# The last head's second half weighted in two passes, its rows scaled at once by two engines and stored ahead of the choice of experts

## The chip, the cores and the metric

The kernel runs on one core of a Trainium2 chip. Times are device microseconds (us) of one execution, from start to end. TensorE does the matmuls (PE in the profile; its weight loads are PEld), VectorE (DVE), ScalarE (ACT) and GpSimd (POOL) do the rest, and SyncE (SP), ScalarE and GpSimd issue DMAs.

## The reference, cut to what matters

```python
# attention: q, k, v are (2, 8, 768, 64), proj is (64, 6)
q_bits = (einsum('bhsd,dk->bhsk', q, proj) > 0); k_bits likewise
mask = q_bucket[:, :, :, None] == k_bucket[:, :, None, :]      # 6 bits make a bucket
scores = where(mask, q @ k.T / 8, -1e9)
attn = exp(scores - max); attn /= attn.sum() + 1e-9
x = (attn @ v) as 1536 tokens x 512                            # 8 heads x 64
# choice of one expert of 8 per token, then its two layers
logits = x @ w_gate                                            # (1536, 8)
expert_idx = argmax(logits); gate = softmax(logits)[expert_idx]
y[token] = gate * (relu(x[token] @ w1[e]) @ w2[e])             # e = expert_idx[token]
# dense layers
h = y @ w_in; out = elu(h) @ w_out                             # 512 -> 2048 -> 512
```

## The kernel before, in words

It is one program with a hand-written instruction list for each engine; semaphores set the order between them. Matmuls of full precision are made of float32r parts: a value is split into a high part and the rest (hi and lo), and the products of the parts are added.

**Attention.** The 2 x 8 = 16 heads are worked off one after the other, each with six query tiles of 128 rows (units). A loop body covers two heads (12 slots, one for each unit); the first and the last body and a short rest, `body(PAIRS)` with five slots, are unrolled. In slot s TensorE makes the scores of unit s; VectorE finds the maximum, GpSimd makes scale and bias, ScalarE the exponentials (`probs`). Two slots later TensorE turns them (L637, bank `ps_t`), ScalarE moves the high part (`pt_hi`, L874), VectorE the low part (`pt_lo`, L1079), six key tiles in two halves; each low part counts `lo_moved` up by one, so a unit adds two. When three units of a head (a half, 384 query columns) are there, TensorE weights the values: for each of six key tiles one matmul with `pt_hi` and one with `pt_lo` of 384 columns into `ps_o` (L653, L654); the weights loaded into the array are the split values (`v2`, v_split). ScalarE moves the result to `o_sb` (L891). When both halves of a head are there, `finish_head` (L602) turns it with six f32 matmuls (one for a query tile, each recorded as two) into `ps_p`: 64 columns of the head's rows and 8 columns of its share of the gate logits. VectorE scales both by 1/sum (`inv`): `move_rows` (L1048, L1052) writes `logit_parts` and `x_rows`.

The rest `body(PAIRS)` finishes the last head (15): transposes of its units 4 and 5 in slots 0 and 1, the weighting of its second half in slots 2 and 3 (after all of its low parts), `finish_head` in slot 4.

**Choice of experts.** VectorE then adds the last head's logits (L1132), finds the best expert for every token (L1144 to L1150), and TensorE counts (L676, L678). VectorE works out the slot of each token (L1159 to L1167) and marks it against the slots of tiles 0, 1 and 2 (`is_slot`, L1172, 12 operations each); TensorE finds from these which token's row stands in each slot of the tile (`find_rows`, L688), VectorE makes `rows_of` (L1179), and GpSimd gathers the rows for the tile from `x_tokens` in DRAM into `x_direct` (L549) and scatters all tokens to `x_slots` (L553). `x_tokens` is written in three stores, the last one with head 15's 64 columns of tokens 768 to 1535, issued by ScalarE (L910) once VectorE has made them (L1154, behind the choice of the expert). ScalarE turns to the exponential (L908) and the early weights of expert 1 (L976) after that. SyncE's third and fourth loads of weights wait for the first step of the routing (`rt` 1).

**Experts and dense layers.** 19 tiles of 128 slots. TensorE turns the gathered tile (L714), ScalarE and VectorE split it (L918, L1206), then the tile's matmuls run (L700 to L702, 512 columns), with the weights that GpSimd splits in the meantime; then three blocks of dense layers. TensorE's order there is fixed by the program.

Of the kernel before, what the change touches and what calls it, by code (L numbers as in the profile page):

```python
# [13 lines left out]
P = 128  # L14
# [6 lines left out]
def attention_moe_mlp(nc, q, k, v, proj, w_gate, w1, w2, w_in, w_out, out):  # L21
# [65 lines left out]
    with ExitStack() as ctx:  # L87
# [141 lines left out]
        def sem(name):  # L229
            return ctx.enter_context(nc.semaphore(name))  # L230
# [7 lines left out]
        bits_made, gates_in, logits_moved = sem("bits_made"), sem("gates_in"), sem("logits_moved")  # L238
        split_v_hi, v_split = sem("split_v_hi"), sem("v_split")
        scale_ready, scored, max_found, bias_ready, exp_done = sem("scale_ready"), sem("scored"), sem("max_found"), sem("bias_ready"), sem("exp_done")  # L240
        guarded, inverted = sem("guarded"), sem("inverted")
        turned, hi_moved, lo_moved = sem("turned"), sem("hi_moved"), sem("lo_moved")
        weighted, o_moved, finished = sem("weighted"), sem("o_moved"), sem("finished")
        stage_in = [sem(f"stage_in{b}") for b in range(4)]
# [336 lines left out]
        def _(pe):  # L581
# [15 lines left out]
            def finish_head(hf):  # L597
# [5 lines left out]
                              start=True, stop=True)  # L603
                last.then_inc(finished, 1)

            def body(i):
                for s in slots_of(i):
                    n = i * SPP + s
                    j, u = s // QT, s % QT
                    h = i * 2 + j  # L610
                    if live(i, s, 0, UNITS):
                        if u == 0 and isinstance(i, int) and i == 0 and j == 0:
                            pe.wait_ge(first_copied, 4)
                            pe.wait_ge(first_moved, 3)
                        if u == 0:
                            pe.wait_ge(placed, h * 48 + 48)
                        if not (isinstance(i, int) and n < 2):
                            pe.wait_ge(exp_done, n - 1)
                        for half in range(2):
                            to = ps_s[:, 2 * (s % 2) + half, 0:HW]  # L620
                            cols = slice(half * HW, half * HW + HW)
                            mm(to, qk_lo[j][:, u * P:(u + 1) * P], key_hi[j][:, cols], start=True, stop=False)  # L622
                            last = mm(to, qk_hi[j][:, u * P:(u + 1) * P], key_lo[j][:, cols], start=False, stop=True)  # L623
                        last.then_inc(scored, 1)
                    if u == 1 and has_next(i, j):
                        pe.wait_ge(prep_moved, chunks_before(h) + u)
                        turn_qk(u, ps_p)
                    if u in (2, 3) and has_next(i, j):
                        pe.wait_ge(prep_moved, chunks_before(h) + u)
                        project(1 - j, u - 2, ps_p)  # L630
                    if live(i, s, 2, UNITS):
                        for half in range(2):
                            if not (isinstance(i, int) and n < 3):
                                pe.wait_ge(lo_moved, n * 2 - 6 + half + 1)
                            for t in range(HALF):
                                kt = half * HALF + t
                                last = nc.tensor.transpose(ps_t[:, half, t * P:(t + 1) * P], probs[:, (s - 2) % 4, kt * P:(kt + 1) * P], ident[:])  # L637
                            last.then_inc(turned, 1)
                    if u == 0 and has_next(i, j):
                        pe.wait_ge(raw_qk_in, (h + 2) * 32)  # L640
                        pe.wait_ge(prep_moved, chunks_before(h))
                        turn_qk(u, ps_p)
                    if live(i, s, 5, 2 * HEADS, 3) and (s - 5) % 3 < 2:
                        g, part = (s - 5) // 3, (s - 5) % 3
                        G = i * 4 + g
                        gb, jv = g % 2, g // 2 % 2
                        if part == 0:
                            pe.wait_ge(lo_moved, G * 6 + 6)
                            pe.wait_ge(v_split, i * 2 + g // 2 + 1)
                            if not (isinstance(i, int) and i == 0 and g == 0):  # L650
                                pe.wait_ge(o_moved, G)
                        for kt in range(part * HALF, (part + 1) * HALF):
                            mm(ps_o[:, 0:HW], v2[jv][:, kt].rearrange("p a d -> p (a d)"), pt_hi[gb][:, kt], start=kt == 0, stop=False)  # L653
                            last = mm(ps_o[:, 0:HW], v2[jv][:, kt].rearrange("p a d -> p (a d)"), pt_lo[gb][:, kt], start=False, stop=kt == QT - 1)  # L654
                        if part == 1:
                            last.then_inc(weighted, 1)
                    if u == FINISH_AT and has_last(i, j):
                        pe.wait_ge(prep_moved, chunks_before(h) + (4 if has_next(i, j) else 0))
                        finish_head(h - 1)

# [23 lines left out]
            def find_rows(k):  # L684
# [3 lines left out]
                    last = mm(found[k], is_slot[:, k, t], token_parts[:, t], start=t == 0, stop=t == TT - 1)  # L688
                last.then_inc(rows_found, 1)

            find_rows(0)
            find_rows(1)
            pe.wait_ge(rt_plan, 1)
# [154 lines left out]
        def _(act):  # L848
# [8 lines left out]
            def body(i):  # L857
                first = isinstance(i, int) and i == 0
                for s in slots_of(i):
# [18 lines left out]
                    if live(i, s, 0, UNITS):  # L878
                        c = slice(s % 4, s % 4 + 1)
                        act.wait_ge(bias_ready, n + 1)  # L880
                        if not (first and s < 4):
                            act.wait_ge(turned, n * 2 - 6)
                        a(probs[:, s % 4].rearrange("p (h c) -> p h c", h=2), ps_s[:, 2 * (s % 2):2 * (s % 2) + 2, 0:HW], ACT.Exp,  # L883
                          bias=stats[:, 2, c], scale=stats[:, 1, c], accum_out=sums[:, j, u:u + 1]).then_inc(exp_done, 1)
                    if live(i, s, 6, 2 * HEADS, 3) and (s - 6) % 3 == 0:
                        g = (s - 6) // 3
                        G = i * 4 + g
                        act.wait_ge(weighted, G + 1)
# [17 lines left out]

            act.wait_ge(rt, RT_SHIFTED)
            a(route[:, 3], route[:, 2], ACT.Exp).then_inc(rt_exp, 1)  # L908
            act.wait_ge(prep_moved, CHUNKS)
            act.dma_start(x_token_rows[:, QT:TT, DM - D:DM], x_rows[:, QT:TT, DM - D:DM]).then_inc(x_stored, 16)  # L910


            def load_xg(t):
# [62 lines left out]
                a(wh[:, EC * CH + c * CH:EC * CH + c * CH + CH], stages[c % 4].rearrange("p m f -> p (m f)"), ACT.Copy).then_inc(early_hi, 1)  # L976

            act.sem_inc(hid_moved, 1)
            act.wait_ge(weighted, HEADS * 2)
            for c in range(EC // 2):  # L980
                early_high(c)
            move_xg(0, 0)
# [45 lines left out]
        def _(dve):  # L1028
# [11 lines left out]
            def move_rows(i, hf):  # L1040
                dve.wait_ge(inverted, hf + 1)
                dve.wait_ge(finished, hf + 1)
                if not (isinstance(i, int) and (i == 0 or i == PAIRS)):
# [3 lines left out]
                scale = inv[:].rearrange("p (t o) -> p t o", o=1)  # L1047
                v_.tensor_tensor(logit_parts[:, ds(hf % H, 1), ds(hf // H * QT, QT), :].rearrange("p o t e -> p (o t) e"), made_rows[:, :, D:XR],  # L1048
                                 scale.to_broadcast([P, QT, E]), ALU.mult).then_inc(logits_moved, 1)
                if isinstance(i, int) and i == PAIRS:  # L1050
                    return
                v_.tensor_tensor(x_rows[:, ds(hf // H * QT, QT), ds(hf % H * D, D)], made_rows[:, :, 0:D],  # L1052
                                 scale.to_broadcast([P, QT, D]), ALU.mult).then_inc(prep_moved, 1)

            def body(i):
# [3 lines left out]
                for s in slots_of(i):  # L1059
# [23 lines left out]
                    if u == FINISH_AT and has_last(i, j):  # L1083
                        if isinstance(i, int) and i == PAIRS:
                            v_.memset(chosen[:, TT], 0.0)
                            v_.tensor_reduce(LG[:, QT:TT], logit_parts[:, 0:H - 1, QT:TT].rearrange("p h t e -> p t e h"), AX.X, ALU.add)
                        move_rows(i, h - 1)


            for q, (test, size) in enumerate(((ABOVE, 1.0), (NOT_ABOVE, 1.0), (NOT_ABOVE, -BIG), (ABOVE, -BIG))):  # L1090
# [37 lines left out]
                dve.wait_ge(rt, done[0])  # L1128

            dve.wait_ge(rt_const, 8)  # L1130
            dve.wait_ge(logits_moved, HEADS)
            step(v_.tensor_tensor(LG[:, QT:TT], LG[:, QT:TT], logit_parts[:, H - 1, QT:TT], ALU.add))  # L1132
            r = [route[:, n] for n in range(8)]
            te = [x.rearrange("p (t e) -> p t e", e=E) for x in r]
            et = [x.rearrange("p (e t) -> p e t", e=E) for x in r]
# [5 lines left out]
            def over_t(x):  # L1141
# [7 lines left out]
            step(v_.tensor_reduce(best, te[1], AX.X, ALU.max))  # L1149
            step(v_.tensor_tensor(chosen[:, 0:TT], over_e(best), over_t(ev[:]), ALU.is_equal))  # L1150
            assert done[0] == RT_CHOSEN

            dve.wait_ge(slots_clear, ST * 16)
            v_.tensor_tensor(x_rows[:, QT:TT, DM - D:DM], ps_p[:, 0:QT * XR].rearrange("p (t c) -> p t c", c=XR)[:, :, 0:D],  # L1154
                             inv[:].rearrange("p (t o) -> p t o", o=1).to_broadcast([P, QT, D]), ALU.mult).then_inc(prep_moved, 1)

            dve.wait_ge(rt_count, 1)
            ahead, counts = ps_o[:, 0:TT * E].rearrange("p (t e) -> p t e", e=E), ps_o[:, TT * E:(TT + 1) * E]
# [175 lines left out]
```

## Time and profile before

| | |
|---|---|
| median of 3 runs | 810.99 us (810.89 to 811.6) |
| profiled execution | 810.57 us, span 808.9 us |
| mean granted TensorE clock | 0.988 |
| PE busy in the span | 771.7 us (95%) |
| DVE, ACT, POOL busy | 52%, 42%, 45% |

The span is from the first to the last instruction of the profiled execution; times within it count from its start. The rest of its time lies around it. "Idle before, releaser" says how long an engine stood still ahead of an instruction and what ended that. The granted clock is TensorE's, as a share of full speed.

### The profile page before, as it was taken

Reading aid. Unit: us, or ns where it says so; the run is one execution under the profiler, and the core shown is the slowest. Engines: PE = TensorE matmul, PEld = TensorE weight load, DVE = VectorE, ACT = ScalarE, POOL = GpSimd, SP = SyncE. Lnnn points to the kernel's source line nnn. Section 1 sums busy time; section 2 is a strip of 40 time slices with the busy share of each in tenths; the row PEclk is TensorE's granted clock in tenths of the full one; section 3 lists DMA queues with packets and bytes.
Section 4 is the critical chain, followed back from the end, with each engine's and each line's share of the span. In section 5 each row is a group of like instructions: output and inputs, shape, how many; then the busy total and the mean of one; then the engine's idle time right before and its main releaser. Section 6 shows DMA issues by size and latency. Waiting matters only on the chain.

```text
span 808.9 us, 13956 instructions
## 1 busy us (share of the span) xinstructions
PE 771.7 (95%) x4117; PEld 662.0 (82%) x4118; DVE 418.9 (52%) x768; ACT 343.1 (42%) x688; POOL 360.4 (45%) x459
## 2 busy tenths in 40 slices
PE   5899999999999749999999999999999999999996
PEld 4799999989999637888888888888888888888885
DVE  5888888888888674212212222244433443343332
ACT  4877877787778534212122222222222322222221
POOL 3334443444335253999999999339000100010001
PEclk9999999999999959999999999999999999999999
DMA  6476484445544368666676766512000100010001
GB/s 157 120 207 173 118 213 119 111 121 132 145 118 147 133 188 246 208 204 196 195 206 192 251 193 186 183 53 92 13 14 14 52 1 1 1 52 1 1 0 53
DMA packets 73303, 97.24 MB, mean 120 GB/s; under 512 B 33264, under 2 KB 36080, under 8 KB 73264
## 3 DMA queue, kind: packets, MB, share of 16 engines
q1 hardware_dynamic: 62560, 76.37, 33.9%
q10 hardware_dynamic: 8544, 13.27, 5.0%
q0 software_dynamic: 2160, 7.09, 2.4%
q8 instruction: 24, 0.39, 0.2%
q14 instruction: 15, 0.12, 0.0%
HBM read 59.57 MB, written 19.44 MB: 98 GB/s over the span
## 4 chain that ended last, share of the span: by engine, by line
PE 81%; DMA 5%; DVE 4%; issue 3%; SPq 2%; ACT 2%; POOL 1%; DVEq 0%; POOLq 0%; ACTq 0%
PE ps_s L700 14%; PE ps_s L702 14%; PE ps_s L701 14%; PE ps_t L794 5%; PE ps_t L795 5%; PE ps_t L793 5%; PE ps_t L637 4%; DMA key_lo_mask<-query_lo_hi 3%; PE ps_s L622 3%; PE ps_s L623 2%; PE ps_o L653 2%; PE ps_o L654 2%; PE ps_p L602 2%; PE ps_t L729 2%; DMA query_lo_hi<-query_hi_mask 2%
## 5 line engine op out<-in xcount | busy, mean ns | idle before, releaser
L577 POOL DMA_INDIRECT out_dram<-out_sb,token_of x12 | 11.6, 969 | 229.0 <-ACT out_sb L955 226.3
L883 ACT ACTIVATE probs<-ps_s,stats 128x768 f32<-128x768 f32 x96 | 95.4, 994 | 42.1 <-POOL stats L471 41.5
L1066 DVE TENSOR_REDUCE stats<-ps_s 128x1 f32<-128x768 f32 x96 | 91.5, 953 | 17.8 <-PE ps_s L623 17.4
L1079 DVE TENSOR_TENSOR pt_lo<-ps_t,pt_hi 128x384 fp32r<-128x384 f32 x192 | 96.9, 546 | 6.3 <-ACT pt_hi L874 6.1
L874 ACT ACTIVATE pt_hi<-ps_t 128x384 fp32r<-128x384 f32 x192 | 83.6, 489 | 13.3 <-PE ps_t L637 12.7
L469 POOL TENSOR_SCALAR stats<-stats 128x1 f32<-128x1 f32 x96 | 21.1, 220 | 138.5 <-DVE stats L1066 138.4
L637 PE MATMUL ps_t<-ident,probs 128*128 128x128 f32 x576 | 79.8, 274 | 1.3 <-DVE pt_lo L1079 1.2
L964 ACT ACTIVATE elu_e<-elu_e 128x512 f32<-128x512 f32 x48 | 30.4, 633 | 112.9 <-DVE elu_e L1290 107.9
L522 POOL TENSOR_TENSOR w_lo<-stage,w_hi 128x1024 fp32r<-128x1024 f32 x32 | 77.5, 2422 | 0.0
L522 POOL TENSOR_TENSOR w_lo<-late_stage,w_hi 128x1024 fp32r<-128x1024 f32 x32 | 77.0, 2423 | 0.0
L700 PE MATMUL ps_s<-w_hi,gT_hi 128*128 128x512 f32 x192 | 75.6, 394 | 0.0
L795 PE MATMUL ps_t<-yT_hi,w_lo 128*128 128x512 f32 x192 | 75.0, 391 | 0.0
L794 PE MATMUL ps_t<-yT_lo,w_hi 128*128 128x512 f32 x192 | 75.0, 391 | 0.0
L793 PE MATMUL ps_t<-yT_hi,w_hi 128*128 128x512 f32 x192 | 75.0, 391 | 0.0
L701 PE MATMUL ps_s<-w_hi,gT_lo 128*128 128x512 f32 x192 | 74.8, 390 | 0.0
L702 PE MATMUL ps_s<-w_lo,gT_hi 128*128 128x512 f32 x192 | 74.8, 390 | 0.0
L622 PE MATMUL ps_s<-key_hi_hi,query_lo_hi 128*128 128x384 f32 x192 | 70.3, 366 | 4.4 <-DMA query_lo_hi<-query_hi_mask 2.1
L637 PEld LDWEIGHTS ps_t<-ident,probs 128*128 128x128 f32 x576 | 67.5, 141 | 7.0 <-DVE pt_lo L1079 3.5
L653 PE MATMUL ps_o<-pt_hi,v_split 128*128 128x384 f32 x192 | 69.7, 363 | 1.2 <-DVE pt_lo L1079 1.2
L1212 DVE TENSOR_TENSOR hidT_lo<-ps_t,hidT_hi 128x512 fp32r<-128x512 f32 x38 | 26.1, 686 | 83.6 <-ACT hidT_hi L929 83.6
L623 PE MATMUL ps_s<-key_lo_mask,query_hi_mask 128*128 128x384 f32 x192 | 65.8, 342 | 0.0
L654 PE MATMUL ps_o<-pt_lo,v_split 128*128 128x384 f32 x192 | 64.5, 336 | 0.0
(183 smaller groups left out, 1680.8 us busy)
## 6 DMA issues: line engine op xcount, KB each, us to landing
stage<-in_moe_w_dram SPq DMA_DIRECT2D x72, 256.0 KB, 3.2
late_stage<-in_moe_w_dram SPq DMA_DIRECT2D x56, 256.0 KB, 3.3
key_hi_hi<-query_hi_mask SPq DMA_DIRECT2D x30, 192.0 KB, 3.8
x_slots<-x_rows SPq DMA_DIRECT2D x19, 257.0 KB, 4.8
y_dense<-y_sb ACTq DMA_DIRECT2D x19, 256.5 KB, 3.8
xg<-x_slots ACTq DMA_DIRECT2D x16, 257.0 KB, 4.0
raw_qk<-in_q_dram SPq DMA_DIRECT2D x16, 192.0 KB, 3.2
raw_v<-in_v_dram SPq DMA_DIRECT2D x16, 192.0 KB, 2.8
```

The costliest lines, as they stand in the source:

```text
L522: g.tensor_tensor(wl[:, ds(at + c * CH, CH)], stages[c % 4].rearrange("p m f -> p (m f)"), wh[:, ds(at + c * CH, CH)].bitcast(F32), ALU.su ...
L622: mm(to, qk_lo[j][:, u * P:(u + 1) * P], key_hi[j][:, cols], start=True, stop=False)
L637: last = nc.tensor.transpose(ps_t[:, half, t * P:(t + 1) * P], probs[:, (s - 2) % 4, kt * P:(kt + 1) * P], ident[:])
L700: mm(to, x_hi, wh[:, w], start=start, stop=False)
L701: mm(to, x_lo, wh[:, w], start=False, stop=False)
L702: return mm(to, x_hi, wl[:, w], start=False, stop=stop)
L793: mm(ps_t[:, f % 2], wa, ya, start=k == 0, stop=False)
L794: mm(ps_t[:, f % 2], wa, yb, start=False, stop=False)
L795: last = mm(ps_t[:, f % 2], wb, ya, start=False, stop=k == KD - 1)
L883: a(probs[:, s % 4].rearrange("p (h c) -> p h c", h=2), ps_s[:, 2 * (s % 2):2 * (s % 2) + 2, 0:HW], ACT.Exp, bias=stats[:, 2, c], scale=st ...
L1066: v_.tensor_reduce(stats[:, 0, c], ps_s[:, 2 * (s % 2):2 * (s % 2) + 2, 0:HW], AX.XY, ALU.max).then_inc(max_found, 1)
L1079: v_.tensor_tensor(pt_lo[gb][where], ps_t[:, half, 0:HW].rearrange("p (t c) -> p t c", c=P), pt_hi[gb][where].bitcast(F32), ALU.subtract). ...
```

## The change

The last head's second half is weighted in two passes: query tiles 3 and 4 (256 columns, `ps_o`) as soon as their low parts are there, in slot 1, and query tile 5 (128 columns, `ps_s` bank 0) in slot 2. The f32 products of query tiles 0 to 2 stand behind the first pass, those of 3 and 4 behind the second, and that of 5 in slot 4; they go to three banks (`ps_p`, `ps_t` 1, `ps_t` 0). ScalarE moves the passes apart. VectorE scales the rows and logits of tiles 0 to 2; for tiles 3 to 5 it adds the logits with one fused operation each, and ScalarE scales the rows. ScalarE issues the last store of `x_tokens` right behind them, ahead of the exponential. TensorE waits for ScalarE's three copies (`last_rows`) before it reuses `ps_t`.

```diff
@@ TensorE, new functions
+            def weigh_last(cols, moved, to):
+                pe.wait_ge(lo_moved, (HEADS * 2 - 1) * 6 + moved)
+                pe.wait_ge(v_split, HEADS)
+                pe.wait_ge(o_moved, HEADS * 2 - 1)
+                for kt in range(QT):
+                    v_pair = v2[1][:, kt].rearrange("p a d -> p (a d)")
+                    mm(to, v_pair, pt_hi[1][:, kt, cols], start=kt == 0, stop=False)
+                    last = mm(to, v_pair, pt_lo[1][:, kt, cols], start=False, stop=kt == QT - 1)
+                last.then_inc(weighted, 1)
+
+            def finish_last(units, bank):
+                for u in units:
+                    last = mm(bank[:, u * XR:(u + 1) * XR], o_sb[:, u * P:(u + 1) * P], finish[:, H - 1, :], start=True, stop=True)
+                return last
@@ TensorE, body
-                    if live(i, s, 5, 2 * HEADS, 3) and (s - 5) % 3 < 2:
+                    if isinstance(i, int) and i == PAIRS and s == 1:
+                        weigh_last(slice(0, 2 * P), 4, ps_o[:, 0:2 * P])
+                        pe.wait_ge(prep_moved, CHUNKS - 1)
+                        finish_last(range(0, HALF), ps_p).then_inc(finished, 1)
+                    elif isinstance(i, int) and i == PAIRS and s == 2:
+                        weigh_last(slice(2 * P, HW), 6, ps_s[:, 0, 0:P])
+                        pe.wait_ge(o_moved, HEADS * 2)
+                        finish_last(range(HALF, QT - 1), ps_t[:, 1]).then_inc(finished, 1)
+                    elif isinstance(i, int) and i == PAIRS and s == FINISH_AT:
+                        pe.wait_ge(o_moved, HEADS * 2 + 1)
+                        finish_last([QT - 1], ps_t[:, 0]).then_inc(finished, 1)
+                    elif live(i, s, 5, 2 * HEADS, 3) and (s - 5) % 3 < 2 and not (isinstance(i, int) and i == PAIRS and s > 2):
...
+            pe.wait_ge(last_rows, HALF)
             find_rows(0)
@@ ScalarE, body
+                    if isinstance(i, int) and i == PAIRS and s == 2:
+                        act.wait_ge(weighted, HEADS * 2)
+                        a(o_sb[:, HW:HW + 2 * P], ps_o[:, 0:2 * P], ACT.Copy).then_inc(o_moved, 1)
+                        act.wait_ge(weighted, HEADS * 2 + 1)
+                        a(o_sb[:, HW + 2 * P:S], ps_s[:, 0, 0:P], ACT.Copy).then_inc(o_moved, 1)
+                        act.wait_ge(inverted, HEADS)
+                        act.wait_ge(slots_clear, ST * 16)
+                        act.wait_ge(logits_moved, HEADS + 1)
+                        for u in range(HALF, QT):
+                            if u == QT - 1:
+                                act.wait_ge(rt, 1)
+                            a(x_rows[:, QT + u, DM - D:DM], ps_t[:, u // (QT - 1) ^ 1, u * XR:u * XR + D], ACT.Copy,
+                              scale=inv[:, u:u + 1]).then_inc(last_rows, 1)
+                        act.wait_ge(last_rows, HALF)
+                        act.wait_ge(prep_moved, CHUNKS)
+                        act.dma_start(x_token_rows[:, QT:TT, DM - D:DM], x_rows[:, QT:TT, DM - D:DM]).then_inc(x_stored, 16)
...
             act.wait_ge(rt, RT_SHIFTED)
             a(route[:, 3], route[:, 2], ACT.Exp).then_inc(rt_exp, 1)
-            act.wait_ge(prep_moved, CHUNKS)
-            act.dma_start(x_token_rows[:, QT:TT, DM - D:DM], x_rows[:, QT:TT, DM - D:DM]).then_inc(x_stored, 16)
...
-            act.wait_ge(weighted, HEADS * 2)
+            act.wait_ge(weighted, HEADS * 2 + 1)
@@ VectorE, slot 4 of the rest
-                        move_rows(i, h - 1)
+                            dve.wait_ge(inverted, HEADS)
+                            dve.wait_ge(finished, HEADS)
+                            first_rows = ps_p[:, 0:HALF * XR].rearrange("p (t c) -> p t c", c=XR)
+                            scale = inv[:, 0:HALF].rearrange("p (t o) -> p t o", o=1)
+                            v_.tensor_tensor(logit_parts[:, H - 1, QT:QT + HALF], first_rows[:, :, D:XR], scale.to_broadcast([P, HALF, E]),
+                                             ALU.mult).then_inc(logits_moved, 1)
+                            v_.tensor_tensor(x_rows[:, QT:QT + HALF, DM - D:DM], first_rows[:, :, 0:D], scale.to_broadcast([P, HALF, D]),
+                                             ALU.mult).then_inc(prep_moved, 1)
+                            dve.wait_ge(logits_moved, HEADS)
+                            v_.tensor_tensor(LG[:, QT:QT + HALF], LG[:, QT:QT + HALF], logit_parts[:, H - 1, QT:QT + HALF], ALU.add)
+                        else:
+                            move_rows(i, h - 1)
@@ VectorE, routing
-            dve.wait_ge(logits_moved, HEADS)
-            step(v_.tensor_tensor(LG[:, QT:TT], LG[:, QT:TT], logit_parts[:, H - 1, QT:TT], ALU.add))
+            for u in range(HALF, QT):
+                dve.wait_ge(finished, HEADS + (2 if u == QT - 1 else 1))
+                last = v_.scalar_tensor_tensor(LG[:, QT + u], ps_t[:, u // (QT - 1) ^ 1, u * XR + D:(u + 1) * XR], inv[:, u:u + 1],
+                                               LG[:, QT + u], ALU.mult, ALU.add)
+                if u == QT - 2:
+                    last.then_inc(logits_moved, 1)
+            step(last)
...
-            dve.wait_ge(slots_clear, ST * 16)
-            v_.tensor_tensor(x_rows[:, QT:TT, DM - D:DM], ps_p[:, 0:QT * XR].rearrange("p (t c) -> p t c", c=XR)[:, :, 0:D],
-                             inv[:].rearrange("p (t o) -> p t o", o=1).to_broadcast([P, QT, D]), ALU.mult).then_inc(prep_moved, 1)
```

## Rows read from the trace of the kernel before

**Rows 1.** The page, chain that ended last, shares by engine.

```profile
PE 81%; DMA 5%; DVE 4%; issue 3%; SPq 2%; ACT 2%; POOL 1%; DVEq 0%; POOLq 0%; ACTq 0%
```

**Rows 2.** Windows: length, busy PE, PEld, DVE, ACT, POOL, clock, DMA, GB/s.

```profile
295.70:301.20 5.50, 5.50 (x18) 4.01 (x19) 3.92 (x13) 0.00 (x0) 4.59 (x4) 0.50 0.68 224
301.20:310.00 8.80, 8.80 (x55) 7.02 (x53) 4.20 (x6) 5.36 (x8) 6.97 (x7) 1.00 0.99 328
310.00:510.00 200.00, 199.87 (x980) 165.63 (x979) 52.44 (x94) 49.57 (x101) 187.50 (x113) 1.00 0.69 205
```

**Rows 3.** The chain in order of time: start, us, what.

```profile
281.27 0.26 DVE small L1144
...
284.13 0.18 DVE small L1164
...
285.20 2.05 DVE is_slot L1172 x12
...
290.51 2.22 DVE is_slot L1172 x12
...
293.09 0.97 PE ps_o L714 x4
...
295.70 0.79 PE ps_s L700
...
303.28 0.23 PE ps_s L700
```

**Rows 4.** Timeline, all engines: start, us, engine, line, operation, idle before.

```profile
274.33 0.31 PEld L637 LDWEIGHTS ps_t<-ident,probs 128*128 128x128 f32 x3 [0.15 <-DVE pt_lo L1079]
...
274.98 1.02 DVE L1079 TENSOR_TENSOR pt_lo<-ps_t,pt_hi 128x384 fp32r<-128x384 f32 x2 [0.70 <-ACT pt_hi L874]
...
276.06 0.45 PE L653 MATMUL ps_o<-pt_hi,v_split 128*128 128x384 f32 x1 [1.17 <-DVE pt_lo L1079]
...
276.34 0.33 PE L654 MATMUL ps_o<-pt_lo,v_split 128*128 128x384 f32 x1
...
278.07 0.34 PE L654 MATMUL ps_o<-pt_lo,v_split 128*128 128x384 f32 x1
278.44 0.49 ACT L891 ACTIVATE o_sb<-ps_o 128x384 f32<-128x384 f32 x1 [3.04 <-PE ps_o L654]
...
279.08 1.53 PE L602 MATMUL ps_p<-finish,o_sb 128*128 128x72 f32 x12 [0.67 <-ACT o_sb L891]
280.72 0.21 DVE L1048 TENSOR_TENSOR logit_parts<-ps_p,inv 128x48 f32<-128x48 f32 x1 [3.94 <-PE ps_p L602]
...
282.72 0.56 DVE L1154 TENSOR_TENSOR x_rows<-ps_p,inv 128x384 f32<-128x384 f32 x1
```

**Rows 5.** Timeline of TensorE, the products of head 14 and what follows.

```profile
267.80 1.53 PE L602 MATMUL ps_p<-finish,o_sb 128*128 128x72 f32 x12 [0.24 <-ACT o_sb L891]
269.13 0.42 PE L622 MATMUL ps_s<-key_hi_hi,query_lo_hi 128*128 128x384 f32 x1
```

**Rows 6.** Timeline of TensorE's weight loads, two float32r loads.

```profile
269.10 0.19 PEld L622 LDWEIGHTS ps_s<-key_hi_hi,query_lo_hi 128*128 128x128 f32 x1
269.21 0.19 PEld L623 LDWEIGHTS ps_s<-key_lo_mask,query_hi_mask 128*128 128x128 f32 x1
```

**Rows 7.** ScalarE's groups by form: busy us, mean ns, idle before.

```profile
L918 ACT ACTIVATE xgT_hi<-ps_o 128x512 fp32r<-128x512 f32 x1 | 0.6, 597 | 5.7 <-PE ps_o L714 5.7
L908 ACT ACTIVATE route<-route 128x96 f32<-128x96 f32 x1 | 0.3, 283 | 2.9 <-DVE route L1145 2.9
```

**Rows 8.** The last store of x_tokens by its line, and its landing.

```profile
L910 ACTq DMA_DIRECT2D x_tokens<-x_rows x1: 377/377/377, 283.3 to 283.3; - x1
...
DMA to landing us min/median/max: 4.7/4.7/4.7
```

**Rows 9.** Timeline of GpSimd, the first gather.

```profile
288.92 1.21 POOL L549 DMA_INDIRECT x_direct<-x_tokens,rows_of  x1 [13.02 <-DMA x_tokens<-x_rows]
```

**Rows 10.** DMA issues from 279 to 289: KB each, median us to landing.

```profile
x_direct<-x_tokens,rows_of POOLq DMA_INDIRECT x1, 3.5
```

More of the change, by code:

```diff
@@ L240, in attention_moe_mlp @@
         scale_ready, scored, max_found, bias_ready, exp_done = sem("scale_ready"), sem("scored"), sem("max_found"), sem("bias_ready"), sem("exp_done")
-        guarded, inverted = sem("guarded"), sem("inverted")
+        guarded, inverted, last_rows = sem("guarded"), sem("inverted"), sem("last_rows")
         turned, hi_moved, lo_moved = sem("turned"), sem("hi_moved"), sem("lo_moved")
@@ L656, in body @@
                             last.then_inc(weighted, 1)
-                    if u == FINISH_AT and has_last(i, j):
+                    if u == FINISH_AT and has_last(i, j) and not (isinstance(i, int) and i == PAIRS):
                         pe.wait_ge(prep_moved, chunks_before(h) + (4 if has_next(i, j) else 0))
@@ L884, in body @@
                           bias=stats[:, 2, c], scale=stats[:, 1, c], accum_out=sums[:, j, u:u + 1]).then_inc(exp_done, 1)
-                    if live(i, s, 6, 2 * HEADS, 3) and (s - 6) % 3 == 0:
+                    if isinstance(i, int) and i == PAIRS and s == 2:
[14 more added lines that the diff above has]
+                        act.dma_start(x_token_rows[:, QT:TT, DM - D:DM], x_rows[:, QT:TT, DM - D:DM]).then_inc(x_stored, 16)
+                    elif live(i, s, 6, 2 * HEADS, 3) and (s - 6) % 3 == 0 and not (isinstance(i, int) and i == PAIRS and s > 2):
                         g = (s - 6) // 3
@@ L1049, in move_rows @@
                                  scale.to_broadcast([P, QT, E]), ALU.mult).then_inc(logits_moved, 1)
-                if isinstance(i, int) and i == PAIRS:
-                    return
                 v_.tensor_tensor(x_rows[:, ds(hf // H * QT, QT), ds(hf % H * D, D)], made_rows[:, :, 0:D],
```

## The prediction

> **What bounds the kernel now.** I read the page's chain first. TensorE carries 81% of it [rows 1], so what delays TensorE's work delays the end. Next the windows: from tile 0 of the experts on TensorE does not stop; in the 200 us from 310 on it is busy for 199.87 [rows 2]. Each microsecond by which tile 0's first matmul (295.70) starts earlier should therefore leave at the end, unless the clock takes it back. The stretch ahead of it I read in the chain in order of time [rows 3]: from 281.27 on it is VectorE's list of small routing operations, two sets of twelve is_slot operations (2.05 and 2.22 us), then one turn of x_direct on TensorE and tile 0. VectorE hardly pauses there, and the list is the same before and after the change. So only one moment counts: when that list can begin, the 281.27 of the reduction at line 1144. The timeline ahead of it shows what it waits for [rows 4]: the last query tile's low parts (274.98 to 276.00), twelve matmuls of 384 columns (276.06 to 278.41), ScalarE's move of 384 columns (278.44), six f32 products with the identity and the gate weights, recorded as twelve (279.08), then two VectorE operations (280.72 to 281.27).
>
> **First pass of the weighting.** It needs query tiles 3 and 4 only, that is the low parts before those of 274.98. TensorE's last three transposes begin at 274.33 and their loads are done at 274.64 [rows 4]; the first pass stands right behind them. Its cost: twelve matmuls of 256 columns. 384 columns take (278.07 - 276.34)/10 = 0.173 us from start to start [rows 4], 512 take 0.23 (0.228 over many) [rows 3], so 0.055 per 128 columns and 0.118 for 256. The first gap of a run is 0.28 instead of 0.173 [rows 4]. So 0.28 + 11 x 0.118 = 1.58, until 276.22. Behind it come the three f32 products of query tiles 0 to 2, six records. Twelve took 269.13 - 267.80 = 1.33, so 0.111 each [rows 5], six 0.67, until 276.89. TensorE stood idle for 1.17 us at this place [rows 4]; that idle time is filled, and 0.83 beyond it is now on the path: the second pass starts at 276.89, not 276.06.
>
> **Second pass.** Twelve matmuls of 128 columns, of which the trace has none in this number format with a weight load each. By the columns alone it would be 0.118 - 0.055 = 0.063 apiece. But every matmul here loads 128 x 128 weights, and two such loads are nowhere closer than 269.10 and 269.21, 0.11 [rows 6], which is also the pace of the f32 products, whose 72 columns are too few to set it [rows 5]. Upper end: the load's own length, 0.19 [rows 6], or the 0.173 seen at 384 columns. I take 0.111, as two independent rows have it. First gap 0.21, ten more of 0.111: the last starts at 278.21 and ends 0.23 later (0.34 at 384 columns less 0.107 for 256 fewer columns), 278.44. So the weighting ends where it did (278.41), 0.03 later. The gain lies behind it.
>
> **Behind the weighting.** ScalarE's last move is 128 columns instead of 384. 512 take 0.597 and 384 0.49, so 0.107 per 128 and 0.28 for 128; the 96-element activation took 0.283 [rows 4, 7]. Gain 0.21. The move of the first 256 columns starts when the first pass has ended (276.4) and is over before 277. Of the f32 products, two tiles (3 and 4) run while ScalarE moves the last columns: 4 x 0.111 from 278.32 to 278.76, while that move and its semaphore need until 278.9. Only tile 5 stays behind it: from the first product to VectorE was 280.72 - 279.08 = 1.64 for twelve records; ten fewer at 0.111 make 0.53. Gain 1.11. VectorE needed 281.27 - 280.72 = 0.55 for two operations with a wait between them; now one fused operation of 8 elements per partition is left on the path, 0.20 by the 0.18 of line 1164 [rows 3]. Gain 0.35. Its two sisters for tiles 3 and 4 start at about 279.1 and are over when tile 5 arrives, at 279.4.
>
> **Work at no cost.** VectorE's share of the rows of tiles 0 to 2 (logits 0.2, rows of 192 elements 0.35, the sum 0.2) runs from 277.3 to 278.1, in the 3.94 us that it idled before 280.72 [rows 4]; without that cover it would cost its 0.75. The old x_rows operation (282.72, 0.56) stood in the shadow of the count matmuls [rows 4], so its removal gives nothing, 0.06 at most. ScalarE's three scaled copies of 64 elements (0.25 each, as the 96-element row [rows 7]) run from 279.3 to 280.1, then it issues the store. Behind them in its queue wait the exponential, which VectorE wants only behind the first is_slot set and the first gather's rows (some 7 us of cover; without it 0.3), and the early weights, which move forward too. TensorE's new wait for the copies stands ahead of the search for rows, 4 us later.
>
> **The moved store.** It is issued at about 280.1 instead of 283.3 and landed 4.7 later [rows 8]; that makes 284.8. The POOL's first gather (288.92 [rows 9]) needs the store and rows_of, which VectorE has at 287.88, a moment that moves to 286.24. It landed in 3.5 [rows 10], at 292.4, ahead of the turn of x_direct at 293.09 [rows 3]. So the gather was not on the path before, by 0.7 us, and moves at least as far as the turn does: the early store gives nothing by itself, but it keeps the gather from becoming the wait. The POOL's indirect transfers start some 1 us earlier against VectorE's list. The is_slot set took 2.05 in front of them and 2.22 among them [rows 3], so up to 0.17 may be lost; I take 0, since the second set lay among them already.
>
> **Sum.** -0.03 + 0.21 + 1.11 + 0.35 = 1.64 us earlier for the routing, and so for tile 0 (295.70 to 294.06) and the end. The profiled execution took 810.57 (span 808.9 and 1.67 around it); by the sum it becomes 808.93. Against the median of the runs, 810.99, which is 0.42 above the profiled one, it is 809.35. A change of 0.2% is 1.62 us, which is about what a measurement of this kernel can tell from none: the forecast lies just on that line.
>
> **A rule that gives another time.** If the columns alone set the pace of the second pass, it costs 12 x (0.111 - 0.063) = 0.58 less and the gain is 2.2, 808.8. For it: 384 and 512 columns lie on one line. Against it: the 0.11 between two loads. The Trainium skill (TensorE: Matmul & The Clock Gate, section "Wait — 56ns, not 53.3ns?") says that back-to-back matmuls start N/2.4 GHz plus 2.5 ns apart; by that the 128-column ones would take 0.056 and the sum would be about 2.4, as an estimate from the page. The trace agrees only loosely (0.173 against 0.163 at 384 columns), and no row here shows it at 128.
>
> **Rivals.**
> - Loads slower than I take them. At 0.173 a matmul the second pass costs 0.74 more, the first 0.66 more: gain 0.9 if only the short one suffers, 0.2 if both do (810.1 to 810.8); at 0.19 nothing is left.
> - The clock. From 295.70 to 301.2 TensorE works at a granted 0.50, its 1.2 GHz level, after an idle stretch, then at 1.00 [rows 2]. If the rise stays at the same moment although tile 0 starts 1.64 earlier, half of that is lost: gain 0.8, 810.2. If it comes sooner after the start than the 5.5 us seen, more is won: 2.5 for 1.7 us sooner (808.5), 4.4 if there were no half-clock stretch at all. Nothing in the trace says which; moving with the start lies between.
> - The other side: the store is late. It now leaves together with four loads of 256 KB for the late stage, which SyncE issues once the routing's first step is done. The gather is harmless while it starts before about 287.9 (turn at 291.45, less 3.5). The kernel becomes slower than before only if the gather starts after 289.6. The POOL started 0.9 after the landing of 288.0 [rows 8, 9], so the store would have to take 8.6 us instead of 4.7, and each microsecond beyond adds one: 11 us would give 813.4. Before, it left just behind the same four loads and still took 4.7.
> - The change does not do what it says: the weighting or the rows end no earlier, because another wait (the move of the first 256 columns, head 14's rows) holds the first pass. Then 811.0. All these waits are over by 274.3 in the trace.
>
> **Chances.** Forecast, within 0.4 us: 0.50, split 0.28 to 0.22 by the line of 0.2%. Columns alone 0.13. Clock sooner 0.07. Loads slower 0.12, clock unmoved or later 0.12, store late 0.03, no effect 0.03. Faster by over 0.2%: 0.28 + 0.13 + 0.07 = 0.48. Slower: 0.03 for the store, 0.02 each for loads and clock at their ends, together 0.07. The same: 0.45. The range, 808.4 to 810.7, reaches from the columns' case with some luck of the clock to the slower loads; it leaves out the ends of the clock's case both ways, loads at 0.19 in both passes, and the store, some 0.16.
>
> **What would show it.** The first short matmul near 274.64 and the second pass from 276.9, its starts 0.11 apart (0.06: columns; 0.17: loads); ScalarE's last move of 0.28 near 278.5; the reduction of line 1144's kind near 279.6; the store's issue near 280.1; tile 0 near 294.1; the clock's rise near 299.6. The forecast is wrong if the 128-column pace is not 0.11, if the rise does not follow the start, or if the gather's landing ends the wait ahead of the turn.

## The result, and the profile after

| | before | changed |
|---|---|---|
| median of 20 runs each | 811.72 us (810.48 to 815.07) | 809.40 us (807.89 to 812.13) |
| ratio, changed to before | | 0.9964, 95% interval 0.9954 to 0.9975 |
| profiled execution, its span | 810.57, 808.9 us | 809.56, 807.9 us |

The changed kernel is faster by 0.25 to 0.46%, 2.0 to 3.7 us; the medians lie 2.3 us apart (the ratio is estimated apart from them and is not their quotient, which would be 0.9971). A second set of runs, on the chip of the first experiments, gave 0.9970 (0.9954 to 0.9986), 1.1 to 3.7 us. The forecast was 809.35, a gain of 1.64 us; a gain of over 0.2%, which is what was measured, had a chance of 0.48.

The stretch of the change, from the timeline of all engines of the changed kernel (start, us, engine, line, operation, idle before); it answers to [rows 4]:

```profile
274.37 0.31 PEld L654 LDWEIGHTS ps_t<-ident,probs 128*128 128x128 f32 x3 [0.15 <-DVE pt_lo L1120]
...
274.67 0.36 PE L613 MATMUL ps_o<-pt_hi,v_split 128*128 128x256 f32 x1
...
274.87 0.28 PE L614 MATMUL ps_o<-pt_lo,v_split 128*128 128x256 f32 x1
...
275.01 1.02 DVE L1120 TENSOR_TENSOR pt_lo<-ps_t,pt_hi 128x384 fp32r<-128x384 f32 x2 [0.70 <-ACT pt_hi L903]
...
276.05 0.28 PE L614 MATMUL ps_o<-pt_lo,v_split 128*128 128x256 f32 x1
...
276.17 0.78 PE L620 MATMUL ps_p<-finish,o_sb 128*128 128x72 f32 x6
...
276.75 0.30 PE L613 MATMUL ps_s<-pt_hi,v_split 128*128 128x128 f32 x1
...
276.89 0.28 PE L614 MATMUL ps_s<-pt_lo,v_split 128*128 128x128 f32 x1
...
278.01 0.28 PE L614 MATMUL ps_s<-pt_lo,v_split 128*128 128x128 f32 x1
...
278.12 0.97 PE L620 MATMUL ps_t<-finish,o_sb 128*128 128x72 f32 x6
278.32 0.28 ACT L918 ACTIVATE o_sb<-ps_s 128x128 f32<-128x128 f32 x1 [1.57 <-PE ps_s L614]
278.85 0.51 DVE L1185 SCALAR_TENSOR_TENSOR LG<-ps_t,inv,LG 128x8 f32<-128x8 f32 x3 [1.26 <-PE ps_t L620]
279.33 0.72 ACT L925 ACTIVATE x_rows<-ps_t,inv 128x64 f32<-128x64 f32 x3 [0.73 <-DVE LG L1185]
...
279.39 0.25 DVE L1201 TENSOR_REDUCE small<-LG 128x12 f32<-128x96 f32 x1
...
280.08 0.41 ACTq L929 DMA_DIRECT2D x_tokens<-x_rows  x1
```

The last pair of low parts starts at 275.01, 0.03 later than in [rows 4], and the routing's reduction at 279.39 instead of 281.27. From the one to the other it takes 4.38 us instead of 6.29: 1.91 us less. This difference is the clean measure of what the change does to its own stretch, because the moment at which the last head arrives differs from one execution to the next.

What becomes of it shows further on. The windows of the changed kernel answer to [rows 2] (same columns), and the chain in order of time shows the stretch ahead of tile 2:

```profile
280.60:280.80 0.20, 0.00 (x0) 0.00 (x0) 0.20 (x1) 0.20 (x2) 0.00 (x0) 1.00 0.69 195
280.80:281.00 0.20, 0.13 (x2) 0.14 (x3) 0.01 (x1) 0.20 (x2) 0.00 (x0) 0.73 0.96 317
294.25:297.90 3.65, 3.65 (x9) 2.91 (x10) 3.65 (x12) 0.00 (x0) 3.04 (x3) 0.50 0.66 215
297.90:310.00 12.10, 12.10 (x70) 9.75 (x69) 6.75 (x9) 5.49 (x8) 7.91 (x8) 1.00 0.97 334
310.00:400.00 90.00, 88.88 (x435) 73.45 (x434) 22.18 (x40) 21.85 (x43) 79.05 (x48) 1.00 0.65 195
```

```profile
306.97 5.54 DMA x_slots<-x_rows,pos
312.50 0.02 issue
312.52 2.39 DMA early_info<-x_slots
314.91 0.02 issue
314.93 0.15 DVE y_sb L1277
315.09 0.66 DVE y_sb L1279
315.75 0.61 DVE xgT_lo L1259
316.36 0.29 issue
316.64 0.49 PE ps_s L729
```

Tile 0 starts at 294.25, 1.45 us earlier: 0.4 of the 1.88 is gone, most of it in the count of tokens, because the granted clock fell to 0.50 at 280.89, as the count began. From the end of `chosen` to the first operation that uses the counts VectorE needed 0.98 us, against 0.65 before; in `after_again`, a second profile of the changed kernel (below), the clock fell after the count, at 282.2, and it needed 0.72. The clock rose 3.65 us after tile 0's start, not 5.5, which gave back some 0.9: the transposes of tile 1's hidden values stand at 305.77, before at 308.17, 2.40 earlier. Then TensorE stops ahead of tile 2, for 1.12 us:

```profile
316.64 0.49 PE L729 MATMUL ps_s<-w_hi,xgT_hi 128*128 x1 [1.12 <-DVE xgT_lo L1259]
```

The chain says why. The scatters by GpSimd land at 312.50, SyncE fetches early_info from what they wrote, it lands at 314.91, and VectorE, which works in order, has tile 0's output (which needs it) in front of tile 2's xgT_lo. VectorE's own wait is far longer than TensorE's, in the kernel before (first line) and in the changed one (second line):

```profile
316.32 0.15 DVE L1224 COPY y_sb<-early_info 128x1 f32<-128x1 f32 x1 [3.87 <-DMA early_info<-x_slots]
```

```profile
314.93 0.15 DVE L1277 COPY y_sb<-early_info 128x1 f32<-128x1 f32 x1 [4.89 <-DMA early_info<-x_slots]
```

From tile 2 on (316.64, before 318.03) the kernel is 1.4 ahead; a pause near 446, for which the profile names no releaser, takes it to 1.15, and 1.0 is left at the end of this one execution.

### The profile page after: what moved, and what is told of

Same layout as the page of the kernel before. It is cut to its first block, busy times and chain, and to the rows that moved or that the text cites. A ratio compares the mean times of both kernels' runs of the same rounds, so it can differ in the third digit from the quotient of the medians.

```text
span 807.9 us, 13990 instructions
## 1 busy us (share of the span) xinstructions
PE 771.4 (95%) x4129; PEld 663.1 (82%) x4130; DVE 419.0 (52%) x771; ACT 344.8 (43%) x692; POOL 359.8 (45%) x459
## 4 chain that ended last, share of the span: by engine, by line
PE 79%; DVE 5%; issue 5%; DMA 3%; POOL 3%; ACT 2%; SPq 1%; DVEq 1%; POOLq 0%; ACTq 0%
PE ps_s L729 13%; PE ps_s L731 13%; PE ps_s L730 13%; PE ps_t L823 5%; PE ps_t L824 5%; PE ps_t L822 5%; PE ps_t L654 5%; PE ps_p L602 2%; PE ps_s L639 2%; PE ps_s L640 2%; PE ps_o L682 2%; PE ps_o L681 2%; DVE stats L1107 2%; PE ps_t L758 2%; POOL x_slots L553 2%
## 5 line engine op out<-in xcount | busy, mean ns | idle before, releaser
L681 PE MATMUL ps_o<-pt_hi,v_split 128*128 128x384 f32 x186 | 67.6, 363 | 0.0
L729 PE MATMUL ps_s<-w_hi,xgT_hi 128*128 x152 | 62.3, 410 | 2.9 <-DVE xgT_lo L1259 2.9
```

The lines of the kernel that those rows point to most:

```text
L729: mm(to, x_hi, wh[:, w], start=start, stop=False)
```

## The experiments

Lines are those of each kernel. All comparisons with the kernel before are of the same chip; experiments on different chips are compared by their ratios. "Lag" is the time from the last pair of low parts to the routing's reduction.

**The two halves of the change.** `split_alone` takes ScalarE's copies and store out of the last head's slot and puts the rows and the store where they were:

```diff
             a(route[:, 3], route[:, 2], ACT.Exp).then_inc(rt_exp, 1)
+            act.wait_ge(last_rows, HALF)
+            act.wait_ge(prep_moved, CHUNKS)
+            act.dma_start(x_token_rows[:, QT:TT, DM - D:DM], x_rows[:, QT:TT, DM - D:DM]).then_inc(x_stored, 16)
...
+            for u in range(HALF, QT):
+                v_.tensor_scalar(x_rows[:, QT + u, DM - D:DM], ps_t[:, u // (QT - 1) ^ 1, u * XR:u * XR + D], inv[:, u:u + 1],
+                                 None, ALU.mult).then_inc(last_rows, 1)
```

> The split weighting and the fused logits stay; the rows of query tiles 3 to 5 are scaled by VectorE behind the choice of the expert and the store stands behind the exponential again, as before the change. Theory 1 (all of the gain comes from the routing's earlier start, the store's place gives nothing by itself): as fast as the changed kernel, 2.3 us under the kernel before; the store is issued near 281.9 and the first gather starts at most 0.2 us later than 287.3. Theory 2 (the store's earlier issue is worth something by itself): less than half of the 2.3 us is left, and the gather waits for the store's landing, past 287.6.

`move_alone` is the kernel before with the six row copies on ScalarE, behind the logits, and the store ahead of the exponential:

```diff
+            for u in range(QT):
+                a(x_rows[:, QT + u, DM - D:DM], ps_p[:, u * XR:u * XR + D], ACT.Copy, scale=inv[:, u:u + 1]).then_inc(last_rows, 1)
+            act.wait_ge(last_rows, QT)
+            act.dma_start(x_token_rows[:, QT:TT, DM - D:DM], x_rows[:, QT:TT, DM - D:DM]).then_inc(x_stored, 16)
             act.wait_ge(rt, RT_SHIFTED)
```

> The kernel before with one thing changed: ScalarE scales the last head's rows of all six query tiles as soon as they are made and issues the store ahead of the exponential; the weighting is not split. Theory 1: no change within 0.1% of the kernel before, routing begins at 281.3 as there. Theory 2: 0.8 to 1.5 us faster, because the first gather starts before 288.5.

And the changed kernel again:

> The changed kernel itself on the same chip, for comparison with the others: 2.3 us (0.3%) under the kernel before; routing from 279.4, tile 0 near 294.2, a wait of about 1 us ahead of tile 2 when the clock rises early.

| | median | ratio to before (95%) | lag |
|---|---|---|---|
| split_alone | 809.41 | 0.9973 (0.9959 to 0.9986) | 281.12 - 276.73 = 4.39 |
| move_alone | 812.04 | 1.0003 (0.9990 to 1.0017) | 281.37 - 275.07 = 6.30 |
| after_again | 809.25 | 0.9970 (0.9954 to 0.9986) | 278.80 - 274.42 = 4.38 |

The timeline of GpSimd shows the first gather in move_alone, in split_alone and in the changed kernel, in this order:

```profile
288.98 1.21 POOL L549 DMA_INDIRECT x_direct<-x_tokens,rows_of  x1 [12.99 <-DVE rows_of L1181]
```

```profile
288.79 1.21 POOL L549 DMA_INDIRECT x_direct<-x_tokens,rows_of  x1 [11.13 <-DMA x_tokens<-x_rows]
```

```profile
287.27 1.21 POOL L549 DMA_INDIRECT x_direct<-x_tokens,rows_of  x1 [11.34 <-DVE rows_of L1232]
```

In move_alone the releaser is no longer the store but rows_of, and the gather starts 7.61 us behind the reduction, against 7.65 before [rows 9]: two waits ended at nearly the same moment, and taking one away changed nothing. In split_alone it is 7.67 with the store as releaser: the store's landing is then what comes last, as theory 2 has it, but it holds nothing up. The times of split_alone and of the changed kernel can't be told apart, and move_alone equals the kernel before: as far as intervals of about 0.15% either way show, theory 1 holds and the gain is the split's (with its fused logits).

**Order of the products.** `products_last` moves the products of tiles 0 to 4 behind the second pass:

```diff
-                        finish_last(range(0, HALF), ps_p).then_inc(finished, 1)
...
                         pe.wait_ge(o_moved, HEADS * 2 + 1)
+                        finish_last(range(0, HALF), ps_p).then_inc(finished, 1)
+                        finish_last(range(HALF, QT - 1), ps_t[:, 1]).then_inc(finished, 1)
                         finish_last([QT - 1], ps_t[:, 0]).then_inc(finished, 1)
```

> The changed kernel, but all six f32 products stand behind the second pass. The second pass starts 0.6 us earlier (276.2 instead of 276.75 if the last low parts start at 275.0), and ten of twelve records instead of two stand on the path behind ScalarE's last move: from the last pair of low parts to the reduction it takes about 4.9 to 5.1 us instead of 4.38 (before the change 6.29). If it stays at 4.4, the order of the products gives nothing and the gain is the shorter passes'.

One execution: 810.71 us. Its timeline:

```profile
275.81 1.02 DVE L1119 TENSOR_TENSOR pt_lo<-ps_t,pt_hi 128x384 fp32r<-128x384 f32 x2 [0.70 <-ACT pt_hi L902]
...
276.97 0.24 PE L613 MATMUL ps_s<-pt_hi,v_split 128*128 128x128 f32 x1
...
278.17 0.28 PE L614 MATMUL ps_s<-pt_lo,v_split 128*128 128x128 f32 x1
...
278.48 0.28 ACT L917 ACTIVATE o_sb<-ps_s 128x128 f32<-128x128 f32 x1 [0.93 <-PE ps_s L614]
278.91 0.86 PE L620 MATMUL ps_p<-finish,o_sb 128*128 128x72 f32 x6 [0.46 <-ACT o_sb L917]
...
280.86 0.25 DVE L1200 TENSOR_REDUCE small<-LG 128x12 f32<-128x96 f32 x1
```

The lag is 280.86 - 275.81 = 5.05 us, as expected: of the 1.91 us, 0.67 come from having the products behind the first and the second pass, and 1.24 stay without that. How much of the 0.67 arrives at the end was not tested; a single time cannot tell it.

**Does the routing's start set the end?** `routing_later` holds VectorE up after the last logits:

```diff
+            for n in range(14):
+                v_.tensor_tensor(te[7], LG[:], LG[:], ALU.subtract).then_inc(padded_by, 1)
+                dve.wait_ge(padded_by, n + 1)
```

> The changed kernel with 14 needless operations of VectorE (128 x 96, each waiting for the one before, some 0.29 us each, 4 us in all) between the last logits and the reduction that opens the choice of the expert; weighting, rows and the store stay where they are. Theory 1 (the routing's start sets the end one to one): 4 us slower than the changed kernel, 1.1 to 1.7 slower than the kernel before. Rival (something behind it has slack): under 3 us slower than the changed one.

```profile
279.06 4.06 DVE L1196 TENSOR_TENSOR route<-LG 128x96 f32<-128x96 f32 x14
283.16 0.25 DVE L1205 TENSOR_REDUCE small<-LG 128x12 f32<-128x96 f32 x1
```

The delay was 4.1 us. The kernel took 813.26 us against 811.09 of before, ratio 1.0028 (1.0019 to 1.0037); against the changed kernel's 0.9970 that is 0.58%, 4.7 us, with an uncertainty of some 1.5 us from the two intervals. So a later start of the routing costs one to one, within that; no slack hides it. That an earlier start gains one to one does not follow: see tile 2.

**The wait ahead of tile 2.** `after_xg_first` is the changed kernel with VectorE's order in tile 1 turned round; `before_xg_first` the same edit in the kernel before:

```diff
+                if second:
+                    move_xg(t + 1, 1 - odd)
                 if not first:
                     move_y(t - 1, 1 - odd, start=second)
-                if not last:
+                if not last and not second:
                     move_xg(t + 1, 1 - odd)
```

> The changed kernel, but in tile 1 VectorE makes the low part of tile 2's input (xgT_lo) ahead of tile 0's output, which waits for early_info. Theory 3 (TensorE's wait of 1.1 us ahead of tile 2 comes from VectorE standing before early_info, and takes away part of the gain): the wait is gone and the kernel is 0.7 to 1.2 us faster than the changed one, 3.0 to 3.5 under the kernel before. Rival (it only moves on, to the weights or to tile 0's output): at most 0.3 us faster.

> The kernel before with VectorE's order in tile 1 changed as in after_xg_first (tile 2's xgT_lo ahead of tile 0's output). Theory 3 says that the same wait is already there before the change whenever the clock rises soon after tile 0's start: in the trace of before it was 0.1 us with a late rise. So 0.1 us at a late rise and up to 1 us at an early one, 0.3 to 0.8 us faster in the median. Rival (the wait is new with the change): no difference.

The timeline of VectorE in after_xg_first:

```profile
314.45 0.69 DVE L1259 TENSOR_TENSOR xgT_lo<-ps_o,xgT_hi 128x512 fp32r<-128x512 f32 x1 [2.99 <-ACT xgT_hi L961]
316.33 0.15 DVE L1277 COPY y_sb<-early_info 128x1 f32<-128x1 f32 x1 [1.19 <-DMA early_info<-x_slots]
```

xgT_lo is made before early_info lands, and TensorE has no wait at tile 2. In the kernels with the old order the timeline has one: 0.40 in after_again, 0.51 in split_alone, 0.39 in products_last, 0.95 in routing_later, 2.07 in move_alone; in the kernel before TensorE had 3.87 busy in the 4 us from 316 (0.13 lost). So the wait was not made by the change, and the cause of it is shown. The moment itself hangs on the routing: VectorE takes up early_info 34.9 to 35.9 us behind the routing's reduction in all profiles without a delayed scatter or a changed order, before (35.05) and after (35.54 and 35.20), but for move_alone (36.8). The wait's worth is not shown: after_xg_first took 808.85 us, ratio 0.9956 (0.9941 to 0.9971), under the changed kernel by 0.4 us in the medians and by 1.1 in the ratios; before_xg_first 811.09, ratio 0.9992 (0.9978 to 1.0006), 0.7 us under the kernel before. All of this lies inside the uncertainty, and neither theory 3 nor its rival can be called right on the time. In after_xg_first's profile a wait of 0.66 us came up at 446.8 instead.

**The clock.** `before_busy`, `after_busy` and `after_xg_busy` give TensorE 38 needless matmuls, called at four places in its pauses:

```diff
+            def keep_busy(n):
+                for _ in range(n):
+                    mm(ps_s[:, 3], wh[:, 0:P], wh[:, 0:FC], start=True, stop=True)
```

> The kernel before with 38 needless matmuls of 512 columns into an unused bank in TensorE's pauses between the last head and tile 0 (6, 12, 14 and 6 of them), to keep its clock up. If the granted clock stays at 1.00, tile 0's first matmuls lose the 5.5 us at half clock (2.7 us at most); theory 3 caps that: the wait for early_info ahead of tile 2 grows to 2 us and more, and the gain is under 1 us. Rival (clock counts fully): 2 to 2.7 us faster.

> The changed kernel with the same 38 needless matmuls. With the clock at 1.00 tile 0 starts at about 294 and TensorE reaches tile 2 about 1.8 us sooner than in the profile of the changed kernel; by theory 3 the wait ahead of tile 2 becomes 2.5 to 3 us and the kernel is as fast as the changed one within 0.5 us. Rival: 1.5 us faster.

> The changed kernel with both: tile 2's xgT_lo first, and the needless matmuls. If the early_info wait is what swallows the clock's gain, this one is 1.5 to 2.7 us faster than the changed kernel; if another wait stands right behind it (the second gather at tile 1, tile 0's output, the weights), less than 1.2 us.

The windows of after_busy show the clock at 1.00 throughout:

```profile
281.00:294.00 13.00, 10.32 (x66) 7.65 (x65) 10.86 (x58) 3.83 (x5) 6.08 (x6) 1.00 0.52 171
294.00:310.00 16.00, 15.30 (x85) 12.11 (x84) 9.22 (x14) 5.38 (x8) 13.15 (x10) 1.00 0.81 280
```

| | median | ratio to before (95%) | waits in tiles 1 and 2 |
|---|---|---|---|
| before_busy | 812.59 | 1.0011 (0.9995 to 1.0027) | 0.98 for the gather, 0.55 for ScalarE's copy of tile 0's hidden values (hid), 1.89 for xgT_lo |
| after_busy | 810.41 | 0.9985 (0.9970 to 1.0000) | 0.50 for the gather, 0.20 for hid, 3.02 for xgT_lo |
| after_xg_busy | 808.56 | 0.9959 (0.9943 to 0.9975) | 1.53 for the gather, 0.19 for hid |

The needless matmuls took the half-clock stretch away and gained nothing: TensorE came to tile 2 earlier and waited there the longer, as theory 3 says. They did not hold up the routing: in after_busy the first gather starts 7.61 us behind the reduction, in after_again 7.62. By the ratios after_busy is 1.2 us slower than the changed kernel, where at most 0.5 was expected; that too is inside the uncertainty. With the other order as well the ratio is 0.9959, 0.9 us under the changed kernel's and not apart from it or from after_xg_first; there the second gather is what TensorE waits for.

**A delay of the scatters.** `scatter_later` and `xg_first_scatter_later` hold GpSimd up between the first gather and the first scatter:

```diff
+                    for n in range(12):
+                        g.iota(iota_i[:, 0:ST], pattern=[[1, ST]], base=0, channel_multiplier=0).then_inc(padded_by, 1)
+                        pool.wait_ge(padded_by, n + 1)
```

> The changed kernel with 12 short needless operations of GpSimd (about 0.2 to 0.3 us each, 2.4 to 3.6 us in all) between the first gather and the first scatter. Nothing of tile 0 or its start waits for the scatters. Theory 3 (the scatters, early_info and VectorE's place before it hold tile 2): the wait ahead of tile 2 grows by the delay less at most 0.2 us, and the kernel is 2 to 3.5 us slower than the changed one. Rival (TensorE's own work from tile 0 on is the bound): under 0.5 us slower.

> The same delay of GpSimd in the kernel in which tile 2's xgT_lo stands ahead of tile 0's output. Theory 3: TensorE gets past tile 2's start without a wait for VectorE; what is left of the delay comes through the gathers for tiles 1 and 2 and the weights, under 2 us and less than in scatter_later by 1 us or more. Rival (the order does not matter): as slow as scatter_later.

They took 816.81 us, ratio 1.0069 (1.0051 to 1.0086), and 815.68, 1.0058 (1.0042 to 1.0073). Against the changed kernel's 0.9970 the first is 8 us slower for a delay of 3.2 us (the first scatter starts 4.67 us behind the gather instead of 1.52). TensorE's waits in scatter_later (us in all, times, longest; the first line is the one ahead of tile 1, the second the usual one ahead of tile 0):

```profile
PE ps_o L747 <- DMA x_direct<-x_tokens,rows_of: 5.1, 1, 5.1
PE ps_s L733 <- DVE xgT_lo L1263: 1.7, 1, 1.7
```

This was a badly placed delay: the second gather stands behind four scatters and moved from 6.66 to 11.70 us behind the first (3.2 by the delay, 1.9 because the fourth scatter took 2.88 us instead of 0.97), so the stop came at tile 1, where the expectation had only tile 2 in view. After it TensorE also had to start again at a granted clock of 0.50. The second kernel is 0.9 to 1.1 us faster than the first, about what theory 3 asked for, but both are far slower than it allowed: the pair doesn't tell theory 3 from its rival. It does show that GpSimd's list has hardly any slack before tile 1 either.

## Why the prediction was right, point by point

**First pass.** Forecast from 274.64 at 0.118 a matmul until 276.22; measured 274.67, (276.05 - 274.87)/10 = 0.118, until 276.17. The three products took 0.58 instead of 0.67, so the second pass started at 276.75, not 276.89.

**Second pass.** The open size was the pace of 128 columns. It is (278.01 - 276.89)/10 = 0.112, where 0.111 was taken from the spacing of two weight loads and of the f32 products (two loads stand 0.10 apart at 242.3, so the pair named was not quite the closest). The rival by columns alone (0.063) is out for float32r matmuls with a load each, and so is the slow load (0.173). The Trainium skill's rule for back-to-back matmuls (TensorE: Matmul & The Clock Gate, section "Wait — 56ns, not 53.3ns?") gives 0.056 at 128 columns; the trace has twice that here.

**Behind it.** ScalarE's move 0.28 as forecast, from 278.32 (forecast 278.47). The reduction came at 279.39; the sum gives 279.63. The gain of the stretch is 1.91 us where the sum had 1.64: the costs were set a little too high, by 0.09 in the first products and 0.07 in the first gap of the second pass. With the matmuls' own ends (278.29, forecast 278.44) that makes 0.18 of the 0.27, counted from the low parts; 0.09 lies behind the weighting.

**Work at no cost** was free: VectorE's rows of tiles 0 to 2 ended at 277.6, and taking the old x_rows operation away gave nothing (0.72 from `chosen` to the counts in after_again, 0.65 before).

**The moved store.** Issue forecast 280.1, measured 280.08. It took 6.0 us to land instead of 4.7, so it landed at 286.1, and rows_of stood at 286.33: harmless by 0.25 us only; in after_xg_busy it took 6.3, the gather had to wait for it and started 7.93 us behind the reduction instead of 7.6. That moving it gives nothing by itself is what split_alone and move_alone show.

**What failed** is a sentence at the start: that TensorE does not stop from tile 0 on, so that each microsecond at tile 0 leaves at the end unless the clock takes it. The window of 200 us read for it began at 310 and had 0.13 us missing; behind this 0.13 stood VectorE's 3.87 us wait for early_info. In these profiles, what tile 0 wins beyond what the scatters win is lost at tile 2. The profiled gain did not collapse there because the scatters hang on the same routing and moved with it: the gather by 288.92 - 287.27 = 1.65 us. The same cap blunts the clock's rival where the clock rises early: the earlier rise of the profiled execution was worth 0.9 us and was taken back by the wait of 1.12.

**What was luck.** The forecast of 809.35 and the measured 809.40 lie 0.05 apart because two differences cancel: the forecast started from 810.99, the median of three runs, where 20 runs of the same kernel gave 811.72, and the gain was 1.64 by the sum, 2.3 by the medians. On the way, too, terms that the sum had at nothing set each other off: in the profile the lead was 1.88 at the reduction, 1.45 at tile 0, 2.40 in tile 1, 1.4 from tile 2 on and 1.0 at the end. The sum was right on the stretch of the change, by mechanism and nearly in size; the path from there to the end was not what it took it to be.

**What stays open.** The timed gain of the first set, 2.0 to 3.7 us, lies just above the stretch's 1.91; that of the second, 1.1 to 3.7, includes it. The profiles do not close the sum: the pair shown differs by 1.0 us at the end, less than the medians say. The last head's low parts began anywhere between 274.1 and 276.9 in the profiled executions, for reasons ahead of the change, so single runs scatter by more than the rest. No run here tells whether the end gains more than the stretch, or how much of the 1.91 the wait at tile 2 takes in the median of many runs.

## What to carry to other kernels

When the last step of a stage waits for a late slice, do the part that the slice doesn't touch ahead of it, and count what is left behind it: here the matmuls ended only 0.15 us sooner, counted from the last low parts, and the other 1.76 lay in the shorter move, in two product records instead of twelve, and in one fused operation instead of two. Before saying that the bounding engine never waits, look for the 0.1 us that it does wait, and ask how long the engine that released it had waited itself. Two waits that end together (the store and rows_of, 0.1 us apart) give nothing when only one is shortened.

## What the runs showed of the hardware

- Float32r matmuls with a 128 x 128 weight load each start 0.112 us apart at 128 columns, 0.118 at 256 and 0.173 at 384. From 256 to 128 columns hardly anything is saved; the loads start 0.11 apart there too, so that they set the floor is likely, but no run here leaves them out.
- The same store of 192 KB took 4.6 to 6.3 us to land in the profiles of these kernels, beside the same four loads of 256 KB (4.7 before, 6.0 and 5.2 in two executions of the changed kernel).
- TensorE's granted clock fell from 1.00 to 0.50 at 280.89 in the changed kernel, 1.8 us after its last product, and at 282.2, 3.7 us after it, in a second execution of the same kernel, where the count of tokens came in between at full clock. The first fall lay at the start of the count of tokens and cost about 0.3 us there.
- The clock rose again 3.65 and 6.0 us after tile 0's start in these two executions, 5.5 in the kernel before and 3.0 in split_alone.
- Thirty-eight needless matmuls of 512 columns in TensorE's pauses kept the granted clock at 1.00 from 281 to 310 in after_busy.
